# The result's matmuls of a pair in one run of 36 behind the gate's products

**Trace summary.** How to read it: one execution, slowest core, us unless ns; L and a number is a source line. 1 busy time by engine, 2 the same in 40 slices (tenths; PEclk the granted TensorE clock), 3 DMA queues, 4 the chain that set the end, 5 groups by cost and what they waited for, 6 DMA issues and landing times.

```text
span 1698.8 us, 26246 instructions
## 1 busy us (share of the span) xinstructions
PE 1683.0 (99%) x10248; PEld 1472.6 (87%) x10248; DVE 819.2 (48%) x1368; ACT 505.6 (30%) x885; POOL 306.8 (18%) x244
## 2 busy tenths in 40 slices
PE   7999999999999999999999999999999999999999
PEld 6888888888888888888889999999999999999998
DVE  6456555655555464544344434444434444344434
ACT  4433332333332332323331232232232224123222
POOL 4343222322223220001111021020011002102000
PEclk9999999999999999999999999999999999999999
DMA  9124333332323231001276455445446444543541
GB/s 359 32 94 155 116 120 105 119 108 101 120 99 119 97 127 36 25 0 62 87 270 244 145 197 211 162 172 218 173 145 233 173 160 183 206 172 142 199 173 37
DMA packets 42097, 241.86 MB, mean 142 GB/s; under 512 B 4032, under 2 KB 4032, under 8 KB 30656
## 3 DMA queue, kind: packets, MB, share of 16 engines
q1 hardware_dynamic: 41472, 240.14, 39.0%
q10 hardware_dynamic: 576, 1.05, 0.2%
HBM read 193.99 MB, written 47.19 MB: 142 GB/s over the span
## 4 chain that ended last, share of the span: by engine, by line
PE 98%; DVE 1%; ACT 0%; DMA 0%; issue 0%; DVEq 0%
PE banks L770 64%; PE banks L857 31%; PE banks L751 1%; PE banks L731 1%; PE banks L738 1%; DMA qk_in<-in_qk 0%; PE banks L792 0%; DVE probs L570 0%; DVE rowsum L563 0%; ACT expd L385 0%; DVE rowsum_eps L565 0%; DVE expd L557 0%; DVE rowmax L555 0%; ACT x_hi L512 0%; DVE value L621 0%
## 5 line engine op out<-in xcount | busy, mean ns | idle before, releaser
L857 PE MATMUL banks<-x_op,ring 128*128 128x384 f32 x3024 | 540.1, 336 | 0.6 <-ACT first_product L456 0.5
L857 PEld LDWEIGHTS banks<-x_op,ring 128*128 128x128 f32 x3024 | 528.5, 188 | 8.5 <-ACT first_product L456 1.1
L770 PE MATMUL banks<-act_hi,weights 128*128 128x512 f32 x1152 | 358.4, 392 | 0.0
L770 PE MATMUL banks<-x_hi,weights 128*128 128x512 f32 x1136 | 354.8, 393 | 0.7 <-DVE act L601 0.7
L770 PE MATMUL banks<-wo,a_ring 128*128 128x512 f32 x1296 | 308.0, 391 | 0.0
L770 PEld LDWEIGHTS banks<-wo,a_ring 128*128 128x128 f32 x1296 | 242.3, 188 | 48.0
L770 PEld LDWEIGHTS banks<-act_hi,weights 128*128 128x128 f32 x1152 | 213.9, 188 | 43.2
L615 DVE TENSOR_TENSOR u<-first_product,banks 128x384 f32<-128x384 f32 x144 | 79.8, 554 | 355.7 <-PE banks L857 354.5
L770 PEld LDWEIGHTS banks<-x_hi,weights 128*128 128x128 f32 x1136 | 210.0, 188 | 45.6 <-DVE act L601 0.9
L770 PE MATMUL banks<-act_lo,weights 128*128 128x512 f32 x576 | 224.6, 390 | 0.0
L770 PE MATMUL banks<-x_lo,weights 128*128 128x512 f32 x568 | 221.6, 390 | 0.0
(11 more groups left out here) (63 smaller groups left out, 1042.8 us busy)
## 6 DMA issues: line engine op xcount, KB each, us to landing
ring<-gv_scratch SPq DMA_DIRECT2D x72, 1792.0 KB, 7.3
gv_scratch<-prep_parts SPq DMA_DIRECT2D x24, 896.0 KB, 4.3
qk_in<-in_qk SPq DMA_DIRECT2D x36, 512.0 KB, 5.1
y_scratch<-stage SPq DMA_DIRECT2D x9, 1024.0 KB, 5.0
y_in<-y_scratch SPq DMA_DIRECT2D x6, 1536.0 KB, 6.8
raw<-in_w SPq DMA_DIRECT2D x16, 512.0 KB, 12.9
v_rows<-in_v SPq DMA_DIRECT2D x32, 256.0 KB, 2.7
out<-z_rows SPq DMA_DIRECT2D x5, 1536.0 KB, 11.2
```

The lines of the kernel that those rows point to most:

```text
L770: last = nc.tensor.matmul(dst, stationary, moving, start=start and j == 0, stop=stop and j == 2)
L857: last = nc.tensor.matmul(dst, w_parts[:, a, :], x_parts[:, b, :], start=BEGINS[j] and k == 0 and i == 0, stop=k == KH - 1 and i == 2, ski ...
```

**Starting point.**

| | before |
|---|---|
| median of 3 runs | 1700.62 us (1700.54 to 1701.06) |
| profiled execution | 1700.63 us, span 1698.8 us |
| TensorE (PE) busy | 1683.0 us, 99% of the span |
| VectorE (DVE), ScalarE (ACT), GpSimd (POOL) busy | 48%, 30%, 18% |
| granted TensorE clock | 9 tenths or more in every slice |
| chain that ended last | TensorE 98% |

**Reference program.**

```python
def _moe2_ref(x, w_gate, w_val, w_out) -> np.ndarray:
    gate = 1.0 / (1.0 + np.exp(-(x @ w_gate)))
    val = x @ w_val
    return (gate * val @ w_out).astype(np.float32)
```

**Modification.** In the second of the two halves (w = 1, value) no parts are issued, and in the first (w = 0, gate) all twelve of the pair before:

```diff
                         for j in range(NOPS):
                             make_product(span, p, NOPS * w + j, first)
                             if first and p == 0 and w == 0 and j == 4:
                                 y_block(TILES - 1, FB1 - 1)
-                        for k in range(6 * w, 6 * w + 6):
+                        for k in range(12 * (1 - w)):
                             if p > 0:
                                 z_part(span, p - 1, k, first)
                             elif not first:
```

**Predicted.** TensorE was taken to bound the second feed-forward stage; four losses of 16.3, 9.4, 9.1 and 1.9 us sum to 36.7 us, taken as 35 us on top of 1700.6 us, giving 1736 us (1729 to 1741 us).

**Outcome.** New time over old: 1.0204, so slower.

The changed kernel takes 1734.75 us (median of 5 runs, 1734.5 to 1736.88) against 1700.64 us: 2.0% slower, ratio 1.0204 with a 95% interval of 1.0192 to 1.0215.

A forecast was written before the change was run, and what follows sets the result against it.

The forecast's parts named there:

- Nothing to be won, since no gap shows at a switch between products and result matmuls: Second feed-forward stage on TensorE: result matmuls start at once after the products, so the change can win nothing.
- 24 plain junctions at 0.68 us, 16.3 us: Gate products straight after value's: third product waits 0.29 us for ScalarE's copy, fourth 0.39 us for VectorE; 16.3 us in all.
- Five junctions with ScalarE's evacuation ahead of the copy, 0.29 + 1.58 us each, 9.4 us: After the first pair of spans 1 to 5, ScalarE evacuates three result banks before the copy; 9.4 us in all.
- Five span boundaries, held by GpSimd's last operand, 1.8 us each, 9.1 us: At span boundaries the gate's seventh product needs GpSimd's last operand, ending the gate 1.8 us later; 9.1 us in all.
- The last run of 36 waits 1.86 us for the first split: At the stage's end, the last 36 result matmuls wait for the first split after the value half; 1.9 us.
- Sum 36.7, taken as 35 us for overlap with the loads of weights: Whole stage: four terms sum to 36.7 us; some should overlap with weight loads, so 35 us was taken.
- The rival, that the gaps of the one direct succession belong to the start of the stage: Elsewhere ScalarE, VectorE and GpSimd keep ahead, nothing is lost, time stays at 1700.6 us; chance of same 0.03.

**Why the prediction was right.**

The kernel became 34.1 us slower because the result's matmuls behind the value half were not only work: they covered the time that ScalarE, VectorE and GpSimd need at the end of a value half before the next gate products can run on. Moved behind the gate half they cover nothing that TensorE waits for. Shown twice: with all 36 result matmuls of a pair behind the value instead of the gate, the kernel took 1705.07 us, and 22.79 us for a pair in mid-stage against 22.85 us before, so the one run of 36 is not what costs; and with TensorE's order left as changed, but the end of the value's tail put behind the next pair's first two reads on ScalarE and VectorE, the kernel took 1712.95 us, and no junction inside a span waited.

The forecast was 1736 us (1729 to 1741 us); 1734.75 us were measured. A junction is a place where the next pair's gate products follow the value products directly: 24 plain ones inside the six spans, five after the first pair of a span, where ScalarE also empties three result banks, and five at the end of a span, where GpSimd makes the next span's operands. What a junction lost is read from the time from the first load of the value half to the end of the gate half, 14.71 us before and 15.24 us at a plain junction after. Term by term:

- *Nothing to be won, since no gap shows at a switch between products and result matmuls.* Nearly: a pair without the middle switches is 22.85 - 22.79 = 0.06 us shorter, some 2 us over the stage. It is too small to change the outcome, and it is contained in the differences below.
- *24 plain junctions at 0.68 us, 16.3 us.* The mechanism was right and the releasers were the ones named: 0.36 us for ScalarE's copy and 0.33 us for VectorE's add. The size was off. A junction became 0.53 us longer, 12.7 us in all, since the load's idle time is not all lost time: 84 product matmuls without a stop take 14.65 us, so that a junction of 15.24 us lost 0.59 us of the 0.69 us shown, and 0.06 us came back from the missing switches.
- *Five junctions with ScalarE's evacuation ahead of the copy, 0.29 + 1.58 us each, 9.4 us.* 1.73 us each, 8.7 us. With the evacuation moved behind the copy the junction shrank from 16.44 to 15.27 us, the plain length within 0.03 us.
- *Five span boundaries, held by GpSimd's last operand, 1.8 us each, 9.1 us.* Right engine, too small: 2.24 us each, 11.2 us. The step that failed took GpSimd's pass from the kernel before as it stood: there its last piece ended 15.47 us after the value half began (1278.80 - 1263.33), in the changed kernel 16.07 us (1154.32 - 1138.25), 0.60 us later. Of that the last piece gave 0.31 us (2.15 instead of 1.84 us) and the three before it 0.33 us (5.77 instead of 5.44 us; their rows stand below). With the gate 4 us earlier, more of VectorE's splits and multiplies run beside that pass; that they are what slowed it is read from the timelines and not tested by itself. The forecast also left out the 0.17 us that the seventh product waited at a boundary already before: 1.82 + 0.60 - 0.18 = 2.24. With GpSimd's work halved the kernel took 1723.39 us, 11.4 us less, so the pass, with what it does to VectorE's instructions beside it, is the whole of this term.
- *The last run of 36 waits 1.86 us for the first split.* 1.90 us.
- *Sum 36.7, taken as 35 us for overlap with the loads of weights.* The terms as measured give 34.5 us. The plain junctions were set 3.6 us too high and the boundaries 2.1 us too low, the errors partly cancelled, and the 1.7 us taken off were a guess; that the forecast came within 1.3 us is in part luck. That the idle time of loads is not all lost was the right reason, though its amount (0.10 us a plain junction, 2.4 us) was not worked out.
- *The rival, that the gaps of the one direct succession belong to the start of the stage.* It fell: the same two waits recur at each plain junction of the changed kernel, 0.28 to 0.37 and 0.31 to 0.40 us.

GpSimd's three pieces ahead of its last one at a span boundary, in the timeline of the kernel before and then of the changed kernel:

```profile
1271.56 5.44 POOL L370 TENSOR_TENSOR x_op<-t_sum,x_op 128x768 fp32r<-128x768 f32 x3
```

```profile
1146.45 5.77 POOL L370 TENSOR_TENSOR x_op<-t_sum,x_op 128x768 fp32r<-128x768 f32 x3
```

The losses add up: with the last pair of each span restored to 18 result matmuls behind each half the kernel took 1721.91 us, 12.8 us less, against 13.1 us for boundaries and tail.

**What to carry to other kernels.**

Where an engine at 99% alternates between two kinds of work, look at what the other engines finish under each block before moving one: a block is worth as cover what the next work would wait for without it, up to that wait (here nine of the 36 result matmuls behind the value, half of the cover before, took back 28.9 of 34.1 us). One place in the trace before where two pieces already follow each other without cover can price all others, if the queues of the reading engines are the same there (here 0.68 us forecast and 0.53 us measured); where another engine's pass is moved beside new neighbours, as GpSimd's was, its length has to be priced anew. And where two product banks are freed by engines that have other work queued, the reads that free them belong ahead of work that is not yet needed: that reordering alone, with TensorE's order as changed, gave back 21.8 us.

**What the runs showed of the hardware.**

VectorE's instructions with two operands in SBUF were stretched while GpSimd ran its two-operand subtractions: the split and the multiply of 128x384, 0.55 us away from a boundary, took up to 1.90 us at the boundary of the changed kernel from 1138.25 on, while adds with an operand in PSUM kept 0.55 us. Its timeline with all engines:

```profile
1148.63 1.90 DVE L626 TENSOR_TENSOR a_ring<-value,a_ring 128x384 fp32r<-128x384 f32 x1
...
1150.45 0.54 DVE L615 TENSOR_TENSOR u<-first_product,banks 128x384 f32<-128x384 f32 x1
1150.92 1.72 DVE L621 TENSOR_TENSOR value<-gates,value 128x384 f32<-128x384 f32 x1
...
1152.17 2.15 POOL L370 TENSOR_TENSOR x_op<-y_in,x_op 128x768 fp32r<-128x768 f32 x1
```

GpSimd lost far less (2.15 us instead of 1.84 us for its last piece). The Trainium skill, "GPSIMD Engine Reference", section "8. Key points", says that GpSimd shares its SBUF interfaces with VectorE, with contention for VectorE instructions that have two SBUF inputs; the trace agrees, and adds which side paid more here.

TensorE's granted clock fell after broken stretches. With all result matmuls behind the value half it was 0.71 in the 9.9 us after the 4.24 us wait, that is partly at 1.2 and partly at 2.4 GHz; in the profiled execution of the changed kernel 0.84 over 10.7 us, after one boundary's waits of 0.33, 1.11 and 1.10 us, where a run of 36 result loads took 9.24 us instead of 8.11 us. At the boundary from 1138.25 on, with waits of 0.28, 1.11 and 1.10 us, the following run took 8.12 us. The same fall (0.84, and 9.14 and 9.13 us for the 36 loads) came at the fifth boundary with the value's tail put behind the next pair's reads, and at the first with ScalarE's evacuation later. Why one boundary and not the others is open.
